# Attention, mixer and experts in one launch: folds by transposes with the division moved to the mixer, and the experts' weight split and first weight loads rearranged

### What is the reference?

```python
# attention: 4 batches, 8 heads, 1152 keys, 576 pooled queries, head width 64
q_pool = q.reshape(B, H, S // 2, 2, D).mean(axis=3)
scores = scale * np.matmul(q_pool, k.transpose(0, 1, 3, 2))
attn = np.exp(scores - np.max(scores, axis=-1, keepdims=True))
attn = attn / (np.sum(attn, axis=-1, keepdims=True) + 1e-09)
x = np.matmul(attn, v)                      # then heads side by side: (4, 576, 512)
# mixer: w_in 512x1024, w_spatial 576x576, w_out 512x512
h = np.maximum(x @ w_in, 0.0)
u, v = h[..., :512], h[..., 512:]
v_n = (v - mean(v)) / np.sqrt(var(v) + 1e-06)
x = (u * (np.einsum('ts,bsd->btd', w_spatial, v_n) + b_spatial[None, :, None])) @ w_out
# experts: e is the argmax of x @ w_gate, or the token before's, by a local gate
h = np.maximum(x[b, s] @ w1[e], 0.0)        # w1[e] 512x1024
out[b, s] = p[e] * (h @ w2[e])              # w2[e] 1024x512
```

### What does the change do?

In attention a fold is a transpose of the whole 128x128 block, and VectorE adds its two halves with a reduction as it evacuates it. The output is stored undivided; GpSimd puts the row sums (plus 1e-9) beside it, in two extra columns per pair of heads (`move_sums`). In the mixer VectorE inverts the sums of a whole batch (`invert_x`) when all five tiles are there, GpSimd multiplies x in place (`normalise_x`, five operations of 128x512), and TensorE waits for that instead of the load. In the experts the low parts of the second half of the second weights go from GpSimd to VectorE, at the end of the tile; all of VectorE's first-weight splits come before that; the matmuls wait for the two halves separately. The first load of the next first weights is issued when the first rows are in, ahead of a cast, and the second weights of that expert are asked for only when it has landed.

```diff
             def fold(g):
                 for i, n in enumerate(FOLDS[g]):
-                    mm = nc.tensor.matmul(misc[:, i * DH:(i + 1) * DH], out_t[:, n * P:(n + 1) * P],
-                                          two_idents, start=True, stop=True)
+                    mm = nc.tensor.transpose(misc[:, i * P:(i + 1) * P], out_t[:, n * P:(n + 1) * P], ident)
...
+            def move_sums(par, j):
+                if par == 0:
+                    pool.wait_ge(s["x_stored"], 48 * j + 1)
+                    pool.sem_inc(s["pool_go"], 1)
+                else:
+                    nc.gpsimd.tensor_scalar(x_rest[:, 0:DH + 2:DH + 1],
+                                            row_sum[:, SHARED:SHARED + 1].to_broadcast([P, 2]), 1e-9, None, ALU.add)
+                nc.gpsimd.tensor_scalar(
+                    x_pair[:, :, par * (XW - 1)], row_sum[:, par * (SHARED + 1):par * (SHARED + 1) + SHARED],
+                    1e-9, None, ALU.add).then_inc(s["sums_moved"], 1)
...
+                if n == 5:
+                    move_sums(0, j)
+                elif n == 8:
+                    move_sums(1, j)
...
-                nc.vector.tensor_tensor(
-                    x_pair[:, t:t + 2, par], misc[:, i * DH:(i + 2) * DH].rearrange("p (t d) -> p t d", t=2),
-                    row_inv[:, two[0]:two[0] + 2].unsqueeze(2).to_broadcast([P, 2, DH]), ALU.mult
+                nc.vector.tensor_reduce(
+                    x_pair[:, t:t + 2, 1 + par * DH:1 + (par + 1) * DH],
+                    misc[:, i * P:(i + 2) * P].rearrange("p (t h d) -> p t d h", t=2, h=2), AX.X, ALU.add
                 ).then_inc(s["fold_evac"], 1)
...
+        def normalise_x(b):
+            pool.wait_ge(s["x_inverse"], b + 1)
+            pool.sem_inc(s["scatter_go"], 1)
+            for t in range(QT):
+                rows = x_in[:, t, :, 1:P + 1].rearrange("p k (h d) -> p k h d", h=2)
+                nc.gpsimd.tensor_tensor(
+                    rows, rows, x_inv[:, t * KD:(t + 1) * KD].unsqueeze(3).to_broadcast([P, KD, 2, DH]), ALU.mult
+                ).then_inc(s["x_normed"], 1)
...
-            pe.wait_ge(x_loaded[t], 16 * (b + 1))
+            pe.wait_ge(s["x_normed"], QT * b + t + 1)
...
+        def invert_x(b):
+            for t in range(QT):
+                dve.wait_ge(x_loaded[t], 16 * (b + 1))
+            nc.vector.reciprocal(x_inv[:], shared["x_and_u"][:, 0:QT * KD * XW].rearrange(
+                "p (t c) -> p t c", c=XW)[:, :, 0:XW:XW - 1]).then_inc(s["x_inverse"], 1)
...
         with pool.If(entry(pool, IN_USE, 1) > 0):
+            pool.wait_ge(w1_loaded[1], 16)
             for half in range(2):
                 load2(1, entry(pool, EXPERT, 1), half)
...
-                    first(par, 1, range(4, 9))
-                    pe.wait_ge(s["w2_lo"], PIECES * e + PIECES)
-                    first(par, 1, range(9, 3 * KD)).then_inc(s["first_done"], 1)
+                    first(par, 1, range(4, 3 * KD)).then_inc(s["first_done"], 1)
+                    pe.wait_ge(s["w2_lo0"], 2 * e + 2)
                     pe.wait_ge(s["ht_lo"], 2 * g + 1)
                     second(par, range(2))
                     turn_h(g, 1)
                     second(par, range(2, 4))
                     turn_x(g + 1)
+                    pe.wait_ge(s["w2_lo1"], 2 * e + 2)
                     pe.wait_ge(s["ht_lo"], 2 * g + 2)
                     second(par, range(4, K2)).then_inc(s["second_done"], 1)
...
-        act.wait_ge(s["counts_ready"], 1)
-        x_high(0)
+        act.wait_ge(s["rows_loaded"], 16)
         with act.If(entry(act, IN_USE, 1) > 0):
             load1(1, 1)
+        x_high(0)
...
                 maybe_split(splits, range(1))
                 h_low(g, 1)
+                maybe_split(splits, range(1, 2))
                 x_low(g + 1)
-                maybe_split(splits, range(1, 2))
+                maybe_split(splits, range(2, PIECES))
...
                 take_tag(g + 1)
-                maybe_split(splits, range(2, PIECES))
+                maybe_split(splits, range(PIECES + 2, 2 * PIECES))
```

More of the change, by code:

```diff
@@ L52 @@
 SKIP = 1 << 20
+XW = 2 * DH + 2
 GATE_BELOW = -1.5 * 2.0 ** -23
@@ L60 @@
     ("ones", P),
-    ("fold", DH),
     ("desc", QT * E),
@@ L87, in shape_constants @@
     put("ones", 1.0)
-    put("fold", p % DH == np.arange(DH)[None])
     put("desc", np.tile(E - np.arange(E), QT)[None])
@@ L127, in attention @@
     ident = consts[:, 0:P]
-    two_idents = consts[:, _CONST["fold"][0]:_CONST["fold"][1]]
     k_nat = [sb(f"k_nat{i}", [P, KT, DH]) for i in range(2)]
@@ L147, in attention @@
     row_sum = sb("row_sum", [P, NT])
[L148 to L151, removed]
+    x_pair = sb("x_pair", [P, QT - 1, XW])
+    x_rest = sb("x_rest", [P, DH + 2])
     pad_row = sb("pad_row", [P, ROW])
@@ L161, in attention @@
              "v_split mid_step mid_split pool_go prep_done prep_evac q_turned q_high q_low scores_done neg_done exp_done turned "
-             "win_loaded win_hi pad_step high_done low_done mid_done av_done acc_evac fold_done fold_evac eps_done inv_done x_stored")
+             "win_loaded win_hi pad_step high_done low_done mid_done av_done acc_evac fold_done fold_evac sums_moved x_stored")
     s = {n: sem("a_" + n) for n in names.split()}
@@ L291, in store @@
                 sp.wait_ge(s["fold_evac"], 4 * j + 4)
+                sp.wait_ge(s["sums_moved"], 2 * j + 2)
                 sp.dma_start(
-                    x_dram[j, 0:MAIN].rearrange("(p t) c -> p t c", t=QT - 1),
-                    x_pair[:].rearrange("p t g d -> p t (g d)")).then_inc(s["x_stored"], 16)
+                    x_dram[j, 0:MAIN].rearrange("(p t) c -> p t c", t=QT - 1), x_pair[:]
+                ).then_inc(s["x_stored"], 16)
                 for par in range(2):
-                    sp.dma_start(x_dram[j, MAIN:T, par * DH:(par + 1) * DH],
-                                 x_rest[par * REM:(par + 1) * REM]).then_inc(s["x_stored"], 16)
+                    sp.dma_start(x_dram[j, MAIN:T, par * (DH + 1):(par + 1) * (DH + 1)],
+                                 x_rest[par * REM:(par + 1) * REM, par:par + DH + 1]).then_inc(s["x_stored"], 16)
             for par in range(2):
@@ L428, in step @@
                 high(pt_h[:, 3:6, cols], src, s["mid_step"])
-                for g in range(len(FOLDS)):
-                    if FOLDS[g][-1] == n:
-                        add_eps(g)
                 pool.wait_ge(s["mid_step"], highs)
@@ L645, in step @@
                 if n + 2 < NT or after:
+                    if n + 2 == NT:
+                        act.wait_ge(s["sums_moved"], 2 * j + 1)
+                    if n + 2 == SHARED and before:
+                        act.wait_ge(s["sums_moved"], 2 * j)
                     exp(tile + 2, (n + 2) % NT)
@@ L679, in _ @@
                                     q_piece(0, SHARED).bitcast(F32), ALU.subtract).then_inc(s["q_low"], 1)
[L681 to L686, removed]
             def fold_evac(g, pair):
                 tiles = FOLDS[g]
-                dve.wait_ge(s["inv_done"], 4 * pair + g + 1)
                 if g == 0:
@@ L696, in fold_evac @@
                 if tiles[0] == SHARED:
-                    nc.vector.tensor_scalar(x_rest[:], misc[:, 0:DH], row_inv[:, SHARED:SHARED + 1], None, ALU.mult)
+                    nc.vector.tensor_reduce(x_rest[:, 1:DH + 1], misc[:, 0:P].rearrange("p (h d) -> p d h", h=2),
+                                            AX.X, ALU.add)
                     i = 1
@@ L712, in step @@
                 folds = [job[1] if job and job[0] == "fold" else None for job in jobs]
-                for g in folds:
-                    if g is not None:
-                        invert(g, pair)
                 if folds[0] is not None:
@@ L734, in tail @@
                 for g in (2, 3):
-                    invert(g, j)
                     fold_evac(g, j)
@@ L770, in mixer_and_routing @@
     wgate = sb("wgate", [P, KD, E + 4])
-    x_in = shared["x_and_u"][:, 0:QT * DM].rearrange("p (t k r) -> p t k r", t=QT, k=KD)
-    u_t = shared["x_and_u"][:, QT * DM:].rearrange("p (k s) -> p k s", k=KD)
+    x_in = shared["x_and_u"][:, 0:QT * KD * XW].rearrange("p (t k c) -> p t k c", t=QT, k=KD)
+    u_t = shared["x_and_u"][:, QT * KD * XW:].rearrange("p (k s) -> p k s", k=KD)
+    x_inv = sb("x_inv", [P, QT * KD, 2])
     x_h, x_l = (shared["x_parts"][:, i * KD * TP:(i + 1) * KD * TP].rearrange("p (k s) -> p k s", k=KD)
@@ L832, in mixer_and_routing @@
              "win_lo y_free wout_hi wout_lo zeroed "
-             "x_turned x_hi x_lo v_done v_relu ln_step var_done std_done val_ready val_hi val_lo "
+             "x_inverse x_normed x_turned x_hi x_lo v_done v_relu ln_step var_done std_done val_ready val_hi val_lo "
              "u_done u_ready sp_done gate_step gated_ready gate_hi gate_lo y_done y_ready "
@@ L897, in pool_program @@
     def pool_program(pool):
+        def normalise_x(b):
[6 more added lines that the diff above has]
+                ).then_inc(s["x_normed"], 1)
```

(56 more changed lines are left out.)

4 lines of the change are left out of this document (removed).

### What does the profiler show before the change?

The page is one execution under the profiler, slowest core; times in us unless marked ns, Lnnn a source line. Parts: engine busy times, 40 slices in busy tenths (PEclk is TensorE's granted clock), DMA queues, the critical chain, the costliest instruction groups (busy, mean ns, idle before and its releaser), DMA issues.

```text
span 1181.7 us, 23679 instructions
## 1 busy us (share of the span) xinstructions
PE 1098.2 (93%) x7289; PEld 1015.1 (86%) x7290; DVE 701.6 (59%) x1319; ACT 595.3 (50%) x1168; POOL 578.5 (49%) x739
## 2 busy tenths in 40 slices
PE   5999999999999999999699999999757999799997
PEld 5999999999999999999689999989736787677785
DVE  4878887787878778788544262626613532543522
ACT  4777777777777777777252333324204312522311
POOL 5888888888888888886220010000224400440400
PEclk9999999999999999999798999999868999899999
DMA  6456543345554345543320103010165412430110
GB/s 207 132 150 159 154 130 112 110 141 149 159 148 130 112 109 147 149 119 100 112 71 1 40 31 121 9 67 19 59 211 188 157 36 89 181 121 31 36 45 22
DMA packets 68157, 125.92 MB, mean 107 GB/s; under 512 B 8286, under 2 KB 19678, under 8 KB 68128
## 3 DMA queue, kind: packets, MB, share of 16 engines
q10 hardware_dynamic: 23376, 52.59, 15.1%
q1 hardware_dynamic: 38768, 53.01, 14.8%
q0 software_dynamic: 5984, 19.95, 4.9%
HBM read 69.25 MB, written 57.33 MB: 107 GB/s over the span
## 4 chain that ended last, share of the span: by engine, by line
PE 40%; DVE 4%; DMA 3%; ACT 2%; issue 2%; POOL 0%; DVEq 0%; ACTq 0%; SPq 0%; POOLq 0%
PE second_ps L1679 10%; PE first_ps L1671 8%; PE wide L945 8%; PE tall L945 5%; PE tall L1014 3%; PE smalls L1014 3%; PE ht_ps L1663 1%; DMA w_raw<-moe_w 1%; DMA rows_in<-sorted_tokens 1%; PE xt_ps L1656 1%; DVE spatial_l L1327 1%; DVE val L1321 1%; ACT spatial_h L1181 1%; DVE w_l L1808 1%; PE smalls L1085 1%
## 5 line engine op out<-in xcount | busy, mean ns | idle before, releaser
L667 DVE TENSOR_SCALAR_CACHE_REDUCE probs<-scores 128x1152 f32<-128x1152 f32 x144 | 195.4, 1357 | 84.1 <-PE scores L493 84.0
L493 PE MATMUL scores<-k_t,q_t 128*128 128x384 f32 x960 | 196.4, 342 | 4.0 <-DVE q_t L672 1.9
L640 ACT CAST pt_h<-ring 128x384 fp32r<-128x384 f32 x288 | 138.7, 481 | 95.6 <-PE ring L500 93.5
L500 PE MATMUL ring<-consts,probs 128*128 128x128 f32 x1296 | 180.5, 273 | 0.9 <-DVE pt_l L729 0.9
L602 ACT ACTIVATE probs<-probs,neg_max 128x1152 f32<-128x1152 f32 x144 | 180.8, 1255 | 0.7 <-DVE probs L667 0.7
L518 PE MATMUL acc<-pt_h,v_parts 128*128 128x256 f32 (+1 forms) x576 | 171.4, 319 | 7.3 <-POOL pt_l L350 6.8
L493 PEld LDWEIGHTS scores<-k_t,q_t 128*128 128x128 f32 x960 | 163.0, 189 | 5.5 <-issue 2.3
L518 PE MATMUL acc<-pt_l,v_parts 128*128 128x256 f32 (+1 forms) x576 | 157.5, 295 | 0.0
L500 PEld LDWEIGHTS ring<-consts,probs 128*128 128x128 f32 x1296 | 151.2, 142 | 3.5 <-DVE pt_l L729 2.3
L350 POOL TENSOR_TENSOR pt_l<-mid,pt_h 128x384 fp32r<-128x384 f32 x144 | 145.1, 1008 | 11.8
L729 DVE TENSOR_TENSOR pt_l<-ring,pt_h 128x384 fp32r<-128x384 f32 x288 | 145.6, 547 | 0.0
(11 more groups left out here) (237 smaller groups left out, 2493.1 us busy)
## 6 DMA issues: line engine op xcount, KB each, us to landing
sorted_tokens<-pad_row ACTq DMA_DIRECT2D x16, 2570.0 KB, 12.1
x_and_u<-moe_w POOLq DMA_DIRECT2D x10, 1024.0 KB, 6.0
k_nat<-k SPq DMA_DIRECT2D x32, 288.0 KB, 2.8
v_nat<-v SPq DMA_DIRECT2D x32, 288.0 KB, 5.1
q_nat<-q SPq DMA_DIRECT2D x32, 256.0 KB, 3.0
w_raw<-moe_w ACTq DMA_DIRECT2D x3, 2048.0 KB, 11.3
rows_in<-sorted_tokens SPq DMA_DIRECT2D x23, 257.0 KB, 2.7
x_heads<-x_pair SPq DMA_DIRECT2D x16, 256.0 KB, 2.1
```

What stands on the lines that cost most here:

```text
L493: mm = nc.tensor.matmul(scores[:, c, 0:CK], q_t[:, side, n + par], k_t[par][:, c * CK:(c + 1) * CK], start=(i == 0), stop=(i == len(terms) ...
L500: mm = nc.tensor.transpose(ring[c][:, i * P:(i + 1) * P], probs[n % 3][:, c, i * P:(i + 1) * P], ident)
L640: nc.scalar.copy(pt_h[:, 3 * c:3 * c + 3, n * P:(n + 1) * P], ring[c][:, 0:CK].rearrange("p (i r) -> p i r", i=3)).then_inc(s["high_done"], 1)
L667: nc.vector.tensor_scalar(probs[n % 3][:], scores[:, :, 0:CK], -0.5 * DH ** -0.5, None, ALU.mult, ALU.min, accum_out=neg_max[:, n % 3:n % ...
```

### What were the times without the change?

| | |
|---|---|
| profiled execution | 1183.34 us, its span 1181.7 us |
| TensorE (PE) busy | 1098.2 us, 93% of the span |
| VectorE (DVE) busy | 701.6 us, 59% |
| ScalarE (ACT) busy | 595.3 us, 50% |
| GpSimd (POOL) busy | 578.5 us, 49% |
| 36 to 566 us, attention's loop | PE 522.5, DVE 423.3, ACT 391.6, POOL 441.9 of 530 us |
| 870 to 925 us, the first expert tiles | PE 45.7 of 55 us, granted clock 0.85, DMA 215 GB/s |
| 925 to 1182 us, the later expert tiles | PE 235.8 of 257 us, granted clock 0.98 |
| GpSimd subtraction of 128x384 float32 | 1,008 ns each, 144 times |
| VectorE fold evacuation 128x128, reciprocal | 290 ns and 154 ns (medians), 64 times each |
| the mixer's first five loads of x | issued over 2.81 us from 575.48 us on |

### Faster or slower?

Faster: a run takes 1.1% less time than it did.

The changed kernel took 1167.95 us (median of 4 runs, 1166.63 to 1168.79) against 1180.68 us (1180.19 to 1181.74) for the one before in the same comparison: ratio 0.9889, 95% interval 0.9872 to 0.9907, that is 12.7 us less. The ratio is taken over the runs and not from the two medians; it stands for 13.1 us.

What follows compares the result with a forecast made beforehand. TensorE was taken to bound all three places. Attention minus 10, mixer plus 5 and experts minus 15 summed to 20 us less, 1161 us, range 1152 to 1170 us.

Steps and rivals of the forecast that it cites:

- attention was to give 10 us: Attention's loop: cheaper folds, nine per pair over 16 pairs, take about 10 us off TensorE's time and off the end.
- the experts 15 us: Experts: minus 8 us at their start and minus 7 us after a one-tile expert, 15 us less.
- the mixer to take 5 us: Mixer: plus 4 us at its longer start and plus 1 us in the later batches.
- 0.07 us per fold: Attention's loop: a fold on TensorE falls from 0.18 to 0.11 us, about 10 us in all.
- The price of a transpose, 0.11 us: Attention's folds: priced from three transposes of the same block size that hold TensorE for 0.32 us.
- the division's leaving: Attention: VectorE loses 64 reciprocals, GpSimd's small additions stay about as many; neither is full, so no cost or gain.
- 4 us to its start: Mixer's start: last of five loads, a reciprocal and a GpSimd product stand before the first turn, plus 4 us together.
- 1 us to the later batches: Mixer's later batches: plus 1 us for GpSimd working beside VectorE.
- The one-tile expert: Experts: the 7.0 us wait for first weights' low parts after it shrinks to about 1 us, counted as minus 7 us.
- The first tile: Experts' start: first weights land about 8 us sooner, the 6.3 us low-part wait goes, minus 8 us.
- the strongest way to no gain: Late second weights block ScalarE, eating the experts' 15 us; attention yields nothing: about 1185 us; same 0.02, slower 0.04.
- The short waits at the starts of experts: Experts: three short low-part waits, some 4 us, stay because VectorE now splits second weights there.

### Why the size was missed though the direction was right

The time fell by 12.7 us, and the main cause is attention's loop, in which the folds hold TensorE for less: it took 499.7 us instead of 513.9 us for 15 pairs of heads, 14.2 us less. With the folds alone turned back into products, the rest of the change kept, the loop was 509.6 us and the kernel took 1178.7 us instead of 1167.95 us. The experts gave another 6 to 10 us and the mixer took some 8 to 9 us back. The forecast, 20 us less, had the direction right and all three terms off: attention was to give 10 us, the experts 15 us, and the mixer to take 5 us. Its range of 1152 to 1170 us held the time, in part by luck: attention gave more than forecast while the two others fell short.

**The folds.** The forecast took 0.07 us per fold from the timeline of before, 10 us in all, to come off the end in full because TensorE was busy for 522.5 of 530 us. The sum came out, as undoing the transposes alone cost 9.9 us of the loop, but two errors cancelled in it. The price of a transpose, 0.11 us, came from another place in the kernel; the folds' own rows show 0.07 us, and over the 15 pairs the folds held TensorE for 14.7 us less (26.8 to 12.1 us). And not all of that came off the end: against the kernel with folds by products, TensorE stood 2.2 us longer behind the transposes of k and 1.5 us longer ahead of the products that need GpSimd's low part. What was left out is the division's leaving, which I let cost and gain nothing because VectorE and GpSimd were not full. It gave 4.3 us. An engine that is not full can still be last at one place: TensorE had waited 15 times for GpSimd's low part, 6.8 us in all, and with the division gone from attention and the folds still products it waited 1.6 us. Summed between the rows around this wait, TensorE's time fell by 4.1 us, nearly all of the 4.3 us. With the transposes it waits longer again. The waits before and in the changed kernel:

```profile
PE acc L518 <- POOL pt_l L350: 6.8, 15, 0.5
```
```profile
PE acc L521 <- POOL pt_l L347: 4.1, 15, 0.3
```

How those 4.3 us divide between GpSimd's moved additions and VectorE's dropped reciprocals was not run.

**The division had to leave, in the form that was run.** The same transposes with the division left in attention, as a second operation of VectorE after the reduction, made the loop 515.7 us, longer than before. So in this form the two parts of the edit belong together, and the mixer's cost is the price of the folds' gain; another form of the division in attention was not run. I had expected otherwise: that this kernel would be 5 to 8 us faster than the changed one; it was 7.3 us slower, at 1175.2 us. Of the 16 us between the two loops, TensorE's waits for GpSimd's low part make 4.5 us (8.6 against 4.1 us); the rest is spread over shorter gaps, and what ends each of them was not shown.

**The mixer.** The forecast gave 4 us to its start and 1 us to the later batches. The start cost 5.5 to 6 us: from the first load's issue to the first turn 8.5 us against 3.1 us. All five tiles had landed only when the reciprocal began, 6.8 us after the first issue (562.82 to 569.66). The first tile alone had been enough before, 3.1 us after its issue, so the wait for the loads grew by some 3.8 us (an estimate from these two), where I had counted 2.8 us of issuing. The mis-sized term is the later batches. There GpSimd normalises x just as VectorE ranks the tokens (counts, by scans over the sequence, the place of each token in its expert). Before, VectorE's timeline reads

```profile
751.74 0.51 DVE L1398 TENSOR_SCALAR onehot<-val,consts 8x576 f32<-8x576 f32 x1
752.28 1.41 DVE L1399 TENSOR_TENSOR_SCAN val<-onehot,carry 8x576 f32<-8x576 f32 x1
753.72 0.81 DVE L1400 SCALAR_TENSOR_TENSOR place<-val,consts,onehot 8x576 f32<-8x576 f32 x1
```

and after the change, beside GpSimd,

```profile
676.24 6.32 POOL L900 TENSOR_TENSOR x_and_u<-x_and_u,x_inv 128x512 f32<-128x512 f32 x5 [62.14 <-DVE x_inv L1305]
...
678.30 1.30 DVE L1419 TENSOR_SCALAR onehot<-val,consts 8x576 f32<-8x576 f32 x1
679.64 2.08 DVE L1420 TENSOR_TENSOR_SCAN val<-onehot,carry 8x576 f32<-8x576 f32 x1
681.75 1.42 DVE L1421 SCALAR_TENSOR_TENSOR place<-val,consts,onehot 8x576 f32<-8x576 f32 x1
```

Three operations out of SBUF took 4.8 instead of 2.7 us, the gating came later, and TensorE waited for it for 1.0 us in each of two batches; a wait of this kind is not recorded before. The third batch is the control: GpSimd has nothing left to normalise there, and in the changed kernel the three took 0.51, 1.41 and 0.81 us again, the scan as here:

```profile
808.70 1.41 DVE L1420 TENSOR_TENSOR_SCAN val<-onehot,carry 8x576 f32<-8x576 f32 x1
```

From one batch's ranking to the next it took 65.0 and 64.9 us in all five kernels with the division in the mixer and 63.5 us both times in the three without it, 2.8 us in all. The whole stretch agrees. From the first turn to the first expert rows the five kernels with the division in the mixer took 291.3 to 292.2 us; two of the three without it took 288.1 and 288.4 us, and the third, the profile of before, lost some us to stretches at a granted clock of 0.74 and 0.91. That puts the later batches at about 3 us, where the forecast had 1 us. Moving the normalising away from the ranking was not tried.

**The experts.** The forecast had 15 us; the five profiles with VectorE splitting second weights took 302.2 to 305.5 us from the first turn of expert rows to the end, the two with the old experts 311.6 and 311.9 us, so the gain was 6 to 10 us. Two of its three parts were about right in mechanism:

- The one-tile expert was to gain 7 us. Its interval fell from 21.5 to 14.9 us, because the splits of the next first weights now stand ahead of the result: it kept 13.8 us with the second weights' splits put back on GpSimd and only that order left.
- The first tile was to gain 8 us. The wait went, as TensorE no longer waited 6.3 us in it, but the gain was smaller: the strongest way to no gain that the forecast named happened in part. The second weights came later, ScalarE waited for them at 881.54 and 884.16, the second tile's activation followed only at 886.06, and TensorE waited. Of the 8 us forecast, the interval to the next turn gave 5.3 us (20.8 to 15.5), and the first three intervals together 6.3 us (49.7 to 43.5). Asking for both weights at once did not get the rest back: the interval became 18.0 us and the time stayed, 1168.06 us.
- The short waits at the starts of experts were to stay. They grew, and here the mechanism failed. VectorE now splits second weights at the end of the tile while GpSimd splits the other half (rows below, from the changed kernel), the low part that TensorE's next product needs comes late, and TensorE waits 2.3 us instead of 1.5 us; the intervals went from 14.1 to 14.9 us, and to 16.5 us where the granted clock fell to 0.50 just behind the wait. With all four low parts on GpSimd, as before the change, and the rest of it kept, they were 12.4 and 12.5 us and the kernel took 1162.07 us, against 1179.9 us for the kernel before in that comparison. The split over two engines is thus the part of the edit that costs time.

```profile
909.48 6.66 POOL L1623 TENSOR_TENSOR spatial_l<-x_and_u,spatial_h 128x1024 fp32r<-128x1024 f32 x2 [9.81 <-ACT spatial_h L1774]
...
912.69 4.53 DVE L1843 TENSOR_TENSOR spatial_l<-x_and_u,spatial_h 128x1024 fp32r<-128x1024 f32 x2
```

**VectorE beside GpSimd.** One cause runs through the mixer and the experts: VectorE's operations with all their inputs in SBUF stretch while GpSimd works. With all four splits on GpSimd, a 128x1024 subtraction of VectorE that took 1.21 us alone took 6.07 us beside two of GpSimd's, from 1001.43 to 1007.50 us; in the changed kernel two of them beside GpSimd took 4.5 us, against 2.4 us alone. Scans with an input in PSUM kept their 0.74 and 0.80 us beside GpSimd. The Trainium skill says in "SBUF — State Buffer", section "SBUF: two separate sides", that the port pair the two engines share is "an **exclusive lock**, not a bandwidth split", held for a whole instruction by whichever starts first; the trace agrees on the lock, with 6.07 us for 1.21 us of work, and shows the loser waiting through two instructions of GpSimd, which ended at 1006.40 us. Who started first the rows do not tell: VectorE's begins 0.27 us ahead of GpSimd's.

### What carries over to other kernels?

When work is handed from one engine to another, read what else both do at that moment: VectorE was 59% busy, yet with half of the second weights' splits on it the starts of experts took 14.9 us instead of the 12.4 us with all of them on GpSimd, because its next operation was what TensorE waited for. Work that is split over VectorE and GpSimd at the same moment, with both inputs in SBUF, gains little: two subtractions on each took 4.5 and 6.7 us side by side here, against 2.4 us for two on VectorE alone and 4.7 us for two on GpSimd. And a load that is put back behind a more urgent one has its own reader, whose wait has to be priced as well.

### What was not expected of the hardware?

- The granted clock after the same wait differs from execution to execution. Behind a 2.3 us wait of TensorE at the start of an expert it stayed at 1.00 in the changed kernel, while with the experts changed alone it was 0.50, the lower of the two levels, for the 2 us from 927 to 929, some 2 us after TensorE had work again and though it was busy throughout; the tile took 16.6 instead of 14.9 us. The other three such tiles of 16.5 us, in three executions, also had a 2 us stretch at 0.50 to 0.53 behind that wait. The run with the experts changed alone, stretch by stretch: its length, busy time of PE, PEld, DVE, ACT and POOL, then the clock, the DMA share and GB/s.

```profile
922.50:925.00 2.50, 0.15 (x2) 0.04 (x1) 2.50 (x3) 0.00 (x0) 1.49 (x2) 1.00 0.00 0
925.00:927.00 2.00, 2.00 (x9) 1.63 (x10) 0.50 (x1) 0.00 (x0) 1.79 (x2) 0.85 0.74 135
927.00:929.00 2.00, 2.00 (x7) 1.68 (x6) 0.69 (x1) 0.59 (x1) 0.00 (x0) 0.50 0.97 334
929.00:931.00 2.00, 2.00 (x10) 1.55 (x9) 0.00 (x0) 0.48 (x1) 0.00 (x0) 0.79 0.94 336
931.00:933.00 2.00, 2.00 (x10) 1.62 (x9) 0.75 (x2) 0.11 (x1) 0.00 (x0) 1.00 0.88 360
```

- VectorE's first `x_rest` came between 55.2 and 58.3 us in four executions whose code up to it is the same. Such differences are as large as some terms of the sum, so one trace against one trace misled by 4 us here: 16.7 us between the spans, 12.7 us between the medians.
